# One copy and one mask of 1024 columns for a unit's scores, instead of two of each at 512

**Trace summary.** The page is one execution under the profiler, slowest core; times in us unless marked ns, Lnnn a source line. Parts: engine busy times, 40 slices in busy tenths (PEclk is TensorE's granted clock), DMA queues, the critical chain, the costliest instruction groups (busy, mean ns, idle before and its releaser), DMA issues.

```text
span 791.6 us, 14952 instructions
## 1 busy us (share of the span) xinstructions
PE 768.6 (97%) x5089; PEld 676.4 (85%) x5090; DVE 325.1 (41%) x578; ACT 252.8 (32%) x552; POOL 250.1 (32%) x200
## 2 busy tenths in 40 slices
PE   8899999979999999999999999999999999999998
PEld 7888888868999999999999999888888888888886
DVE  8799998765222222222222224423314332143131
ACT  5556666312222222222222222222312222122130
POOL 3455665457062564726266104200202002000000
PEclk9999999989999999999999999999999999999999
DMA  8777978578284968847478012100111001100001
GB/s 285 284 261 277 307 273 283 200 278 284 80 270 141 296 224 283 265 160 238 163 256 267 30 58 80 40 27 14 40 41 40 13 26 40 40 0 13 27 0 41
DMA packets 43815, 117.68 MB, mean 149 GB/s; under 512 B 5200, under 2 KB 14032, under 8 KB 43776
## 3 DMA queue, kind: packets, MB, share of 16 engines
q1 hardware_dynamic: 19536, 57.77, 22.0%
q0 software_dynamic: 13728, 39.52, 14.7%
q10 hardware_dynamic: 10512, 19.86, 7.4%
HBM read 70.15 MB, written 17.10 MB: 110 GB/s over the span
## 4 chain that ended last, share of the span: by engine, by line
PE 92%; DVE 3%; DMA 2%; issue 2%; ACT 1%; POOL 0%; SPq 0%; POOLq 0%; DVEq 0%; ACTq 0%
PE bank L522 59%; PE last_two L522 12%; PE bank L582 3%; PE bank L427 3%; PE bank L441 3%; PE bank L449 3%; PE bank L472 3%; PE bank L432 2%; PE bank L459 1%; PE bank L556 1%; DMA qk_t<-in_qk 1%; PE bank L629 1%; DVE row_code L1039 1%; DVE ht_r L990 0%; DMA xd<-sorted_y,slot 0%
## 5 line engine op out<-in xcount | busy, mean ns | idle before, releaser
L522 PE MATMUL bank<-xdt,wt 128*128 128x512 f32 x648 | 151.5, 390 | 0.0
L522 PEld LDWEIGHTS bank<-xdt,wt 128*128 128x128 f32 x648 | 121.2, 188 | 25.1
L522 PE MATMUL bank<-wt,ht_r 128*128 x744 | 136.8, 338 | 0.0
L522 PE MATMUL bank<-wt,xt_r 128*128 (+1 forms) x558 | 135.4, 396 | 1.3 <-issue 0.8
L332 POOL TENSOR_TENSOR wt<-stage,wt 128x1536 fp32r<-128x1536 f32 x32 | 112.0, 3500 | 51.9 <-DMA wt<-stage 51.5
L522 PEld LDWEIGHTS bank<-wt,ht_r 128*128 128x128 f32 x744 | 128.0, 188 | 0.1
L522 PEld LDWEIGHTS bank<-wt,xt_r 128*128 128x128 f32 x558 | 102.9, 189 | 22.0 <-issue 1.8
L982 DVE TENSOR_TENSOR ht_r<-bank,ht_r 128x512 fp32r<-128x512 f32 x62 | 40.0, 686 | 124.4 <-ACT ht_r L739 124.4
L411 POOL DMA_INDIRECT xd<-sorted_y,slot x24 | 24.8, 1034 | 197.9 <-PE bank L629 155.4
L522 PE MATMUL bank<-c_r,wp 128*128 128x512 f32 x288 | 66.9, 391 | 0.0
L850 ACT CAST c_r<-c_sb 128x512 fp32r<-128x512 f32 x48 | 29.8, 621 | 111.6 <-DVE c_sb L1123 111.6
(11 more groups left out here) (125 smaller groups left out, 967.9 us busy)
## 6 DMA issues: line engine op xcount, KB each, us to landing
wt<-stage POOLq DMA_DIRECT2D x36, 768.0 KB, 5.3
stage<-in_stream SPq DMA_DIRECT2D x32, 768.0 KB, 5.1
qk_t<-in_qk SPq DMA_DIRECT2D x24, 512.0 KB, 5.6
al_t<-in_alpha SPq DMA_DIRECT2D x24, 258.5 KB
v_nat<-in_v SPq DMA_DIRECT2D x24, 256.0 KB, 4.0
sorted_y<-yn ACTq DMA_DIRECT2D x31, 192.0 KB, 2.2
xn<-sorted_x ACTq DMA_DIRECT2D x30, 192.0 KB, 2.4
stage<-in_stream ACTq DMA_DIRECT2D x6, 768.0 KB, 5.4
```

The lines of the kernel that those rows point to most:

```text
L522: last = t.matmul(dst, lhsT=left(l, c), rhs=right(r, c), start=c == 0 and (l, r) == (HI, HI), stop=c == blocks - 1 and l == LO)
```

**Old kernel.**

| what | value |
| --- | --- |
| median of 3 runs | 791.7 us (789.02 to 798.33) |
| the profiled execution, its own time | 793.37 us |
| span of that execution | 791.6 us |
| TensorE busy over the span | 768.6 us (97%) |
| VectorE, ScalarE, GpSimd busy over the span | 325.1, 252.8, 250.1 us |
| chain of waits that ended last, by engine | PE 92%, DVE 3%, DMA 2%, issue 2%, ACT 1%, POOL 0% |
| busy from 60 to 110 us (attention): PE, DVE, ACT, POOL | 47.29, 46.52, 32.57, 32.00 us of 50 |
| copies of the scores (line 683), 48 of 128x512 | mean 589 ns |
| masks (line 357), 48 of 128x512 | mean 732 ns |
| VectorE's scaling of q (line 901), 24 of 128x512 | mean 883 ns |

**Task.**

```python
def _attn_ref(q, k, v, alpha):            # 4 batches, 8 heads, 768 steps, 48 channels
    B, H, S, D = q.shape
    state = np.zeros((B, H, D, D), dtype=np.float32)
    y = np.zeros_like(q)
    for t in range(S):
        state = alpha[:, :, t, :, None] * state + np.einsum('bhd,bhe->bhde', k[:, :, t], v[:, :, t])
        y[:, :, t] = np.einsum('bhd,bhde->bhe', q[:, :, t], state)
    return y
# then, for each of the 3072 tokens: e = argmax(x @ w_gate), relu(x @ w1[e]) @ w2[e], scaled by two gates
# then: a = x @ w1; b = x @ w2; out = ((a * b) @ w3) @ w_out
```

**Change tried.** The first two PSUM banks become one array of 1024 columns. One ScalarE copy moves both halves of a unit's scores, one GpSimd select masks both, and the semaphores that count copies and masks count one per unit instead of two.

```diff
-        bank = [ctx.enter_context(nc.psum_tensor(f"bank{i}", [P, 512], F32)) for i in range(6)]
+        first_two = ctx.enter_context(nc.psum_tensor("first_two", [P, 1024], F32))
+        bank = [first_two[:, 0:512], first_two[:, 512:1024]]
+        bank += [ctx.enter_context(nc.psum_tensor(f"bank{i}", [P, 512], F32)) for i in range(2, 6)]
...
-                    for r in range(2):
-                        pool.wait_ge(att_in, 2 * i + r + 1)
-                        g.affine_select(out=att[:, i % 2, r, :, :], in_=att[:, i % 2, r, :, :], compare_op=ALU.is_ge,
-                                        fill=0.0, base=0, pattern=[[0, NP], [1, P]],
-                                        channel_multiplier=-1).then_inc(masked, 1)
+                    pool.wait_ge(att_in, i + 1)
+                    scores = att[:, i % 2, :, :, :].rearrange("p r n t -> p (r n) t")
+                    g.affine_select(out=scores, in_=scores, compare_op=ALU.is_ge, fill=0.0, base=0,
+                                    pattern=[[0, 2 * NP], [1, P]], channel_multiplier=-1).then_inc(masked, 1)
...
-                wait(pe, att_in, 2 * i)
+                wait(pe, att_in, i)
...
-                pe.wait_ge(masked, 2 * i + 2)
+                pe.wait_ge(masked, i + 1)
...
-                for r in range(2):
-                    s.copy(att[:, i % 2, r, :, :].rearrange("p n t -> p (n t)"), ps_s[r][:, :]).then_inc(att_in, 1)
+                s.copy(att[:, i % 2, :, :, :].rearrange("p r n t -> p (r n t)"), first_two[:, :]).then_inc(att_in, 1)
```

**After the run.** Change in run time: +0.5%.

The changed kernel took 797.81 us (median of 20 runs, 794.46 to 806.01); the kernel before, in 20 runs, 793.88 us (789.02 to 799.6). The ratio is 1.005, 95% interval 1.003 to 1.007: slower by some 4 us. (The three runs known ahead of the prediction had a median of 791.7 us, so 2.2 us of the distance to it lie in the base.) The profiled execution of the changed kernel has a span of 796.5 us, against 791.6.

The account below looks back on a forecast made before the run. The prediction took TensorE to bound the attention, busy 47.29 us of 50 from 60 to 110 us. Its terms, 24 units times 0 to 0.05 us, summed to about zero, at most 1.2 us: 791 us, between 787 and 796.

Parts of the forecast that it names:

- the likeliest case: Whole kernel: no change that matters, 791 us, between 787 and 796; 87% to within 1%.
- The costs of the instructions: ScalarE's copy of the scores: 1024 columns in 1.0 to 1.05 us, against 1.07 for the overlapped pair.
- 4.2 us of slack take that up: GpSimd's mask: ends 0.3 to 0.5 us later in a unit, absorbed before its reader starts at 132.27 us.
- TensorE sets the pace: Attention, 60 to 110 us: TensorE, busy 47.29 us of 50, bounds the kernel; VectorE at 46.52 us is close behind.
- about zero: Sum on the path over the attention's 24 units: 0 to 0.05 us each, at most 1.2 us.
- The rival named in the prediction: VectorE's scaling of q: later masks push twelve weight thirds into it, up to 0.8 us each, about 801 us; chance 7%.

**Why the prediction was wrong.**

It said 791 us, between 787 and 796, with the likeliest case no change; the kernel took 797.81 us, 0.5% (0.3 to 0.7%) more than before. It gave 87% to a result within 1%, which is what came; the range was too low. Part of the miss is the base: 791.7 us came from three runs, and twenty gave 793.88 us. On that base the range would have reached 798.2 us and held the result, but the forecast itself, no change, would still have missed 3.9 us.

*The costs of the instructions were right.* The estimate for a copy of 1024 columns was 1.0 to 1.05 us; it took 1.01, against 1.07 for the pair. No matmul waited for the copies of the scores or for the masks.

*The step that failed* was "4.2 us of slack take that up". The prediction saw that the mask can start only after both halves are copied, and that it would end later. It measured the slack to the mask's reader on TensorE, and that slack is real: 4.2 us are still there. But the mask also bars another engine, VectorE, which cannot run its scalings of q and k while GpSimd masks or subtracts in SBUF. In 16 of the 24 units of the changed kernel's trace the scores start 0.1 us behind VectorE's scaling of q, and there a delay of VectorE goes straight to TensorE. It was so in 13 units of the kernel before already: that "TensorE sets the pace", which the prediction read from its 47.29 busy us of 50, held for the other units only. The sum should have had a term for VectorE in place of "about zero".

*The main cause* is the later start of the mask. With nothing merged, and only the first of the two 512-column masks made to wait for the second copy, the kernel took 799.01 us, 1.0053 times the kernel before (1.0031 to 1.0076): as much as the change costs. The merged mask behind two separate copies gave 1.0053 as well, and two masks behind one merged copy 1.0076; so neither the two-bank copy nor the one long mask is needed. In all four kernels the mask starts 1.09 to 1.15 us after the beginning of the copies (medians of 24 units); in the kernel before it was 0.66. Making only the first mask wait also moves the masks' end, to 2.73 us from 2.17, where the change leaves it at 2.18; with the merged mask behind two separate copies it is 2.24, so that kernel is the closer likeness.

*Through what it reaches the end* is shown in part. In the traces of the kernel before and the changed one, what VectorE's 48 scalings lost to a mask in front of them rose from 1.0 to 3.9 us, and what they lost to weight subtractions fell from 6.0 to 5.0 us (sums over the traces, with 0.69 us as the time of an undisturbed scaling). When the mask of the changed kernel was cut from 1024 to 128 columns (with the weight subtractions cut as well in both runs), the scalings fell by 3.9 us and the time from 1.0011 to 0.9922 of the kernel before, by the ratios some 7 us: the mask's work on GpSimd reaches the end of the kernel, by more than the scalings show, and the rest of it isn't explained. With all scatters moved behind the attention, where the runs scatter least, the gap between before and after was 3.0 us. One trace of each has 0.30 us in units 12, 15, 16 and 19, where the mask ends 0.3 us later into the scaling of k, and 0.85 us in the last unit, where the scaling finds no gap between two masks, against 0.9 us given back in each of two. It also has some 2.8 us in units 1 to 5, half of it while TensorE's granted clock was at its lower level, after a wait of 2.02 us for VectorE. Delaying GpSimd's transfers alone cost nothing that can be measured (1.001, 0.998 to 1.004).

*What stays open:* in the kernels as they stand, VectorE's waits for the loads of alpha, the decays, differ as well, 6.9 us before and 8.7 in the changed kernel. In the run with only the late masks the scalings took less time (38.6 against 40.2 us), so their loss is not what made it slow; VectorE waited more for alpha and for ScalarE, and the mean granted clock of its runs was 0.9895, against 0.9933 for the kernel before beside them. How much of the 4 us goes by each of these ways cannot be told from one trace of each.

*The rival named in the prediction* was this path, VectorE barred by GpSimd, with 801 us. It put the harm in the weight subtractions pushed onto the scaling of q. These collisions were there before and after, and cost no more after; with the subtractions cut to 16 columns in both kernels the gap was still 2.3 us, with intervals that overlap. What it missed was the mask itself, on the scalings of k and q.

**What to carry to other kernels.**

A slack measured to the reader of a result isn't the whole slack: an engine that is off the chain of waits can hold another one out while it runs, so ask which of its neighbours' instructions overlap it, and what happens when it is moved by a few tenths of a microsecond. Merging two steps of a pipeline makes the second wait for the whole of the first; here that cost more than the saved instructions gave, although they ran on an engine with a third of its time free. Where three runs spread by over 1%, their median is no base for a range of 1%.

**What the runs showed of the hardware that was not expected.**

A ScalarE copy of 1024 columns across two PSUM banks took 1.01 us, a pair of 512 overlapped 1.07: no cost of crossing the banks shows. A GpSimd select of 1024 columns took 1.09 us undisturbed, a pair of 512 took 1.22, one of 128 some 0.33 us on average. VectorE time that is freed does not have to come off the kernel: with the subtractions cut, 6.6 us less of scaling in the kernel before were worth 0.9988 (0.9965 to 1.0011). And TensorE's granted clock was at its lower level (0.5, 1.2 GHz) for 3.4 us or more inside the attention in ten of the eleven traces: from 12.1 to 19.0 us in the changed kernel, where sixteen matmuls of the scores took 2.08 us in place of 1.16.
